# One more batch of weight sums in each attention unit, two in most groups of the mixture, and the first mixture's moving tiles at 192 modulo 256

### What is the reference?

```python
for t in range(S):                                    # attention: B 4, heads 8, S 768, D 48
    cur = einsum('bhd,bhe->bhde', u * k[t], v[t])
    y[t] = einsum('bhd,bhde->bhe', r[t], state + cur)
    state = w[t][..., None] * state + einsum('bhd,bhe->bhde', k[t], v[t])
x = y as (3072, 384)
x = ((x @ w1) * (x @ w2)) @ w3 @ w_out                # first mixture: 384 -> 1024 -> 384
P = exp(x @ w_gate - max)                             # second mixture: 8 experts
for _ in range(8): P /= P.sum(1) ; P /= P.sum(0) ; P *= N / E
out = sum over e of P[:, e] * (relu(x @ w1[e]) @ w2[e])   # 384 -> 1024 -> 384 each
```

### What does the change do?

Three constants. GpSimd makes six batches in each of the units 2 to 11 in place of five, so 60 of the 105 are made before the second mixture in place of 50. In the second mixture its program has two batches in each group from 1 to 15 and three in each from 16 on; before, it had two in groups 2, 3, 4 and 7 and three in the others. And the tiles of the first mixture that TensorE streams (x, ab, and what is allocated behind them) start at 192 modulo 256 bytes of a partition in place of 32; its weights stay at 0 modulo 256, and the second mixture's moving tiles at 64.

```diff
-    FROM_UNIT, PER_UNIT = 2, 5
+    FROM_UNIT, PER_UNIT = 2, 6
...
-        MOVING1, WEIGHTS1, MOVING, WEIGHTS = 32, 0, 64, 0
+        MOVING1, WEIGHTS1, MOVING, WEIGHTS = 192, 0, 64, 0
...
-        per_group = lambda G: 0 if G == 0 else 2 if 2 <= G <= 4 or G == WEIGH_IN else 3
+        per_group = lambda G: 0 if G == 0 else 3 if G > 15 else 2
```

### What did one profiled run look like?

One profiled execution on the slowest core, in us unless ns is written; L12 is line 12 of the kernel. 1 busy time (PEld: TensorE's weight loads), 2 busy tenths in 40 slices (PEclk: granted clock), 3 DMA queues, 4 the chain that ended last, 5 costly groups with the idle time before them and its releaser, 6 DMA issues.

```text
span 2026.4 us, 40259 instructions
## 1 busy us (share of the span) xinstructions
PE 1991.3 (98%) x16048; PEld 1667.8 (82%) x16048; DVE 1354.6 (67%) x2123; ACT 793.2 (39%) x1454; POOL 600.9 (30%) x873
## 2 busy tenths in 40 slices
PE   7999999999999999999999999999999999999999
PEld 5699999999888787877878888888877888888887
DVE  4677777773776777776796566655667665566656
ACT  4545555554534333333333333333334333333332
POOL 2466776770574777770020000000020000000000
PEclk9999999999999999999999999999999999999999
DMA  9443443330367676774434444443443344443442
GB/s 224 106 124 99 116 124 110 110 98 29 107 246 249 225 264 237 268 255 165 171 126 163 146 158 156 131 173 133 156 143 135 133 166 158 148 155 138 162 137 94
DMA packets 118521, 316.11 MB, mean 156 GB/s; under 512 B 11856, under 2 KB 45552, under 8 KB 118336
## 3 DMA queue, kind: packets, MB, share of 16 engines
q1 hardware_dynamic: 102432, 259.07, 39.2%
q0 software_dynamic: 14944, 53.68, 7.8%
q10 hardware_dynamic: 960, 0.79, 0.2%
HBM read 239.87 MB, written 71.27 MB: 154 GB/s over the span
## 4 chain that ended last, share of the span: by engine, by line
PE 91%; DVE 5%; issue 2%; ACT 2%; DMA 0%; DVEq 0%; SPq 0%; ACTq 0%
PE ps L1606 23%; PE ps L1607 22%; PE ps L1608 22%; PE ps L1410 6%; PE ps L1411 5%; PE ps L1412 5%; PE ps L1483 3%; PE ps L1433 2%; PE ps L1522 1%; DVE tb L1333 1%; DVE h_lo L1301 1%; PE ps L1524 1%; DVE tb L1296 1%; PE ps L1505 1%; ACT h_hi L1024 0%
## 5 line engine op out<-in xcount | busy, mean ns | idle before, releaser
L1024 ACT ACTIVATE h_hi<-tb 128x512 fp32r<-128x512 f32 x378 | 238.9, 632 | 608.6 <-DVE tb L1333 571.4
L1606 PE MATMUL ps<-h_hi,w 128*128 128x512 f32 x1152 | 452.8, 393 | 1.5 <-DVE h_lo L1301 1.5
L1607 PE MATMUL ps<-h_lo,w 128*128 128x512 f32 x1152 | 452.5, 393 | 0.0
L1608 PE MATMUL ps<-h_hi,w 128*128 128x512 f32 x1152 | 449.2, 390 | 0.0
L825 ACT ACTIVATE tb<-ps 128x512 f32<-128x512 f32 x378 | 225.2, 596 | 342.0 <-PE ps L1608 333.7
L1301 DVE SCALAR_TENSOR_TENSOR h_lo<-tb,h_hi 128x512 fp32r<-128x512 f32 x382 | 272.1, 739 | 83.8 <-ACT h_hi L1024 81.0
L1296 DVE TENSOR_TENSOR tb<-ps,tb 128x512 f32<-128x512 f32 x252 | 172.9, 687 | 179.9 <-PE ps L1608 179.3
L1292 DVE TENSOR_TENSOR tb<-tb,ps 128x512 f32<-128x512 f32 x252 | 171.9, 685 | 174.0 <-PE ps L1608 173.6
L1333 DVE SCALAR_TENSOR_TENSOR tb<-tb,Pb 128x512 f32<-128x512 f32 x348 | 258.5, 743 | 25.0 <-DVE tb L1296 0.9
L1606 PEld LDWEIGHTS ps<-h_hi,w 128*128 128x128 f32 x1152 | 216.3, 188 | 52.8 <-issue 3.8
L1608 PEld LDWEIGHTS ps<-h_hi,w 128*128 128x128 f32 x1152 | 216.3, 188 | 48.3
(11 more groups left out here) (158 smaller groups left out, 3275.3 us busy)
## 6 DMA issues: line engine op xcount, KB each, us to landing
early<-w_rows SPq DMA_DIRECT2D x63, 1024.0 KB, 5.5
late<-w_rows SPq DMA_DIRECT2D x63, 896.0 KB, 5.1
w<-w_rows SPq DMA_DIRECT2D x128, 384.0 KB, 4.4
w_rows<-batch POOLq DMA_DIRECT2D x105, 384.0 KB, 3.2
w_rows<-w SPq DMA_DIRECT2D x64, 384.0 KB, 3.4
Pb<-p_rows SPq DMA_DIRECT2D x24, 512.0 KB, 6.0
w_raw<-w POOLq DMA_DIRECT2D x16, 576.0 KB, 6.2
w_raw<-w SPq DMA_DIRECT2D x16, 576.0 KB, 6.2
```

The lines of the kernel that those rows point to most:

```text
L1024: nc.scalar.activation(h_hi[:, slot_of(G, b), :], tb[:, t_of(G, b), :], ACT.Relu).then_inc(h_hi_made, 1)
L1606: mm(o, w_hi, x_hi, start=start, stop=False, skip_group_check=True)
L1607: mm(o, w_hi, x_lo, start=False, stop=False, skip_group_check=True)
L1608: return mm(o, w_lo, x_hi, start=False, stop=stop, skip_group_check=True)
```

### How long did it take before?

| what | value |
|---|---|
| median of 3 runs | 2027.51 us (2027.07 to 2029.3) |
| the profiled execution | 2028.23 us, span 2026.4 us |
| granted TensorE clock | 0.999 |
| PE busy | 1991.3 us, 98% of the span |
| PE weight load busy | 1667.8 us, 82% |
| DVE busy | 1354.6 us, 67% |
| ACT busy | 793.2 us, 39% |
| POOL busy | 600.9 us, 30% |
| chain that ended last | PE 91%, DVE 5%, issue 2%, ACT 2% |

### What was predicted before the run?

TensorE was taken to bound both stages that the change touches; 2027.5 us less 1.5 for the second mixture and 2 for the address gave 2024 us, with no stall in attention, 8 times in 10 between 2016 and 2031.

### What happened to the run time?

New time over old: 1.0033, so close to no change.

The changed kernel takes 2036.49 us (median of 21 runs, 2028.62 to 2042.25) beside 2028.62 us for the kernel before on the same chips (21 runs, 2025.70 to 2032.41): a ratio of 1.0033, 95% interval 1.0026 to 1.0041. It is slower by 0.33% (7.9 us between the medians), above the range that was given. Its profiled execution took 2030.43 us, one of the shortest of the 21, so that its trace shows less of the loss than the median does.

A forecast was written before the change was run, and what follows sets the result against it.

The forecast's parts named there:

- no stall in attention: 0 us: Attention: GpSimd's copies are needed by TensorE only some steps later, so a sixth batch a unit stalls nothing, 0 us.
- GpSimd's own sum: Attention units: some 9.3 us added against 8.6 us idle, so GpSimd slips under 1 us each, perhaps 6 us by the last.
- The address: First mixture's moving tiles at 192 modulo 256: no work changed, 2 us gain as a guess, 8 us allowed either way.
- The second mixture: Second mixture: ten batches fewer, GpSimd done some 50 us sooner, TensorE waits less for VectorE, 1.5 us gain.
- The way named as strongest to the other side: Attention: GpSimd's late padding of R makes TensorE wait 1 us in each of the last six units; addresses give nothing; about 2032 us.

### Why was the prediction wrong?

The prediction was 2024 us: no stall in attention from a sixth batch, 1.5 us gained in the second mixture, 2 us gained by the address. The kernel takes 2036.5 us, beside 2028.6 before.

**The step that failed was "no stall in attention: 0 us".** The six batches a unit cost 11.6 us: with them and the new groups, and the address of the kernel before, the kernel took 2040.33 us beside 2028.69, and the part of attention from its fourth unit on grew from 333.4 to 344.7 us, while TensorE's idle time there grew from 1.3 to 11.0 us. Between the kernel with the new address alone (2026.68 us) and the changed kernel (2036.49 us) the difference is 9.8 us.

**The main cause:** GpSimd, whose pauses ahead of the padded R and of its diagonal copies are gone, makes VectorE's operations beside it longer, and VectorE's multiplication of R is on the way to TensorE's next scores. Each level goes like this: TensorE scores, then multiplies slices of the first mixture for 3.28 us (3.19 at the new address); meanwhile VectorE multiplies R and then K, and ScalarE copies the new R into the padded R, 1.27 us; the next scores wait for that copy and for K. One unit of the changed kernel, level 5 (start and duration in us; the split of ab, R, K, the copy, the scores):

```profile
242.89 1.60 DVE L1109 TENSOR_TENSOR ab_lo<-ab,ab_hi 128x256 fp32r<-128x256 f32 x1 [0.48 <-ACT ab_hi L825]
...
244.41 1.52 DVE L1144 TENSOR_TENSOR R<-R,decay 128x512 f32<-128x512 f32 x1
...
245.86 1.09 DVE L1146 TENSOR_TENSOR K<-K,decay 128x512 f32<-128x512 f32 x1
245.97 1.27 ACT L825 ACTIVATE Rpad<-R 64x512 f32<-64x512 f32 x2 [3.11 <-DVE R L1144]
...
247.33 1.09 PE L1483 MATMUL ps<-Rpad,K 128*64 128x128 f32 x16 [1.47 <-DVE K L1146]
247.68 0.42 DVE L1194 TENSOR_TENSOR ab<-ps,ab 128x256 f32<-128x256 f32 x1 [0.23 <-ACT ab L825]
```

Beside the split and R lay GpSimd's copies of the padded R and the first of its diagonal copies. The split took 1.60 us in place of the 0.42 that it has when GpSimd is idle, R 1.52 us in place of 0.68 with GpSimd idle and 1.10 in the kernel before, and TensorE waited 1.47 us. The profile names K for the wait, but K was done at 246.95; ScalarE's copy was done at 247.24. Of the 12 waits ahead of the scores between 100 and 530 us, 7.5 us in all, 11 end so, with ScalarE's copy; the remaining 4.7 us of that stretch are waits ahead of the first mixture's products. The twelfth ends with K. There GpSimd ran a batch's last subtraction beside R and the two copies of the padded R (1.15 and 1.40 us) beside K, and TensorE waited 0.95 us:

```profile
198.00 1.25 DVE L1144 TENSOR_TENSOR R<-R,decay 128x512 f32<-128x512 f32 x1
199.18 2.12 DVE L1146 TENSOR_TENSOR K<-K,decay 128x512 f32<-128x512 f32 x1
```

In the kernel before both took 0.68 us at this level, the fourth, in every unit, since GpSimd stood idle there.

**GpSimd's own sum was too low, and the question put to it was the wrong one.** I had reckoned 4.9 us for a batch and 4.4 us for the wait for the raw blocks, in eight of ten units, against 8.6 us of idle time, and a slip under 1 us a unit, 6 us in the end. The wait came in all ten units and was 5.3 us on average (52.7 us in all), and GpSimd's diagonal copies slipped to 11.2 us behind the end of level 4. I then asked only whether somebody waits for GpSimd's products. Nobody did: no wait of TensorE ends with GpSimd, and with the diagonal copies held back by 8 us in every unit and no work added the kernel took 2028.10 us in one order and 2029.26 in another, beside 2028.06. What I left out was what GpSimd does to VectorE's durations.

The product that reads one operand from PSUM keeps its 0.42 us. From 150 to 480 us of the kernel before the split, whose two operands lie in SBUF, took 426 ns where GpSimd did nothing (19 cases) and 688 ns where GpSimd was at work for at least 85% of it (29 cases), the product with a PSUM operand 425 and 421 ns. The Trainium skill, "SBUF — State Buffer", section "Who interferes with whom", says that a VectorE instruction with two SBUF inputs contends with a GpSimd instruction that reads SBUF, and that one with at most one SBUF input, outside the 2-port modes, does not; the traces agree with both.

**It is where this meets the unit that costs, and not how much of it there is.** The proof is a kernel with the work of the kernel before, in which GpSimd only makes two of its five batches of a unit behind the padded R in place of ahead of it, beside VectorE's levels 3 to 5; at levels 3 and 4 it had been idle for 6 us, at level 5 it had made diagonal copies. It took 2033.13 us beside 2027.84 (ratio 1.0021, interval 1.0011 to 1.0030), with a TensorE wait of 0.5 to 0.7 us in each of nine units, although VectorE was busy for less time in all (225 us in 330, beside 242). In each of the nine units R of level 5 took 1.50 us in place of 1.10, and the scores began 0.10 us after ScalarE's copy. Other disturbances of the same size were absorbed. In their traces they fell on K, or on R of a level where it began early enough. Twelve short additions beside levels 3 and 4 made K of level 4 0.2 us longer and left the time at 2026.92 us beside 2027.87. The padded R alone beside level 4 made K there 0.8 and R 0.14 us longer, with no more idle time of TensorE (the kernel took 2031.16 us beside 2027.87, and where the 3.3 us went is open). A run of 10 us beside levels 5 and 6 made R and K there 2.4 and 2.5 us long together, but K took 1.50 us of level 5 and R only 0.99, and it cost nothing (ratio 1.0000). In these three kernels R of level 5 took 1.0 to 1.1 us and TensorE was idle for 1.5 to 1.7 us from the fourth unit on; in the one that lost, R took 1.5 us and TensorE was idle for 5.0. A kernel in which R of level 5 alone becomes longer was not run, so that this reading rests on the order of events in the traces. In the changed kernel R also began late, up to 2.2 us after the scores at level 4 in place of 0.8 to 1.2, because what VectorE had to do ahead of it took longer: the split of ab up to 1.4 us, or the operations of level 3.

**Why the sixth batch led there.** With the batches as in the changed kernel but the raw blocks not loaded in attention, GpSimd had its 5 us of idle time a unit ahead of the diagonal copies again, and the kernel took 2029.04 us: 7.5 us less than the changed kernel, 2.4 us more than with five batches at the same address. The traces put it lower: from the fourth unit on, attention took 331.6 us with five batches at this address, 335.3 without the loads, 338.3 in the changed kernel. So the wait for the raw blocks, which fell in the idle time before and falls between two batches now, carries about half of the loss by the traces and three quarters by the medians, and the sixth batch's own work, with the new groups, the rest. The wait pushes GpSimd's long operations through the levels, and each unit meets them at another place. Whether the transfers as such, apart from the wait, have a part in it was not tried; the split took 423 to 426 ns with GpSimd idle in both kernels, so that they do not show in its duration.

**What the traces do not hold.** The changed kernel's traced execution is only 2.2 us longer than that of the kernel before: attention has cost it 6.4 us by the start of the second mixture, and the second mixture was 4.2 us shorter. Part of the difference to the medians goes with the granted clock. Four of the 21 executions of the changed kernel had a mean granted clock of 0.997 and took 2039.1 us on average; of 29 of the kernel before none was under 0.998. Executions whose mean clock was 1.0 took 2031.9 us (six) and 2025.8 us (five). So I estimate that some 6 of the 7.9 us are lost at equal clock. Between the first 75 us and the last 5 us only one trace shows a lower clock, that of the kernel without the loads: in the second mixture TensorE waited 3.1 us for ScalarE, and from 676 us on its clock was 1.2 in place of 2.4 GHz for 6.8 us. Whether waits brought it about in the changed kernel was not tested.

**The address.** Said: 2 us gained, as a guess. Measured: 2028.69 to 2026.68 us with it alone (ratio 0.9986, interval 0.9977 to 0.9995), and 2040.33 to 2036.49 us beside six batches. That sign and size held is luck, since nothing stood behind the guess. A matmul of the first mixture follows the next one after 120.3 in place of 123.3 ns, and about half of that is lost again to longer waits. These matmuls take some 320 us up to the second mixture (2,592 of 123 ns), not the 250 that I had put down; the sum did not use it.

**The second mixture.** Said: GpSimd done 50 us sooner, 1.5 us gained. GpSimd stored its last batch 27 us sooner, at 881.6 in place of 908.4 us. In one trace TensorE's waits ahead of two groups of products were 2.3 us shorter in 380 us. The second mixture as a whole took 1486.2 us in the changed kernel's trace and 1490.4 before, but 1487.3 and 1492.2 us in two other kernels with the new groups, and 1486.5 to 1490.2 in seven with the old: a gain of this size is neither shown nor excluded.

The way named as strongest to the other side, 2032 us by TensorE waiting for GpSimd's padding of R, had the right stage and sign. But TensorE never waited for GpSimd's part of the padded R; it waited for ScalarE's part, held up by VectorE.

### What carries over to other kernels?

An engine's idle time is not free to fill because nobody waits for what it makes: ask which instructions of its neighbours run in that time, what they take when it is busy, and which of them is on the way to the engine that bounds the kernel. Here VectorE's operations of two SBUF inputs doubled or tripled beside GpSimd's long ones; on K this was mostly absorbed, on R, with ScalarE's copy still to come, it was not. When a profile names an engine for a wait, look whether it had long been done: here the name hid ScalarE's copy. And count a load into a single buffer as work of the engine that waits for it, as soon as a change moves it from the end of a batch of work into the middle.

### What did the runs show of the hardware that I had not expected?

The address of the streamed operand is worth time: with the first mixture's moving tiles at 192 in place of 32 modulo 256 bytes, and the weights at 0, 128x256 matmuls of 32-bit operands started every 120.3 in place of 123.3 ns, at the same granted clock. All that is allocated behind those tiles moved too, and its part was not tried apart.
